# Attention by pairs of heads: the queries' second copy for the bodies alone and ahead of the loads, the short ends written by ScalarE

### Which function is being tuned?

```python
def attention(q, k, v, tau):                       # (4, 8, 576, 64) each
    scores = np.matmul(q, k.transpose(0, 1, 3, 2)) / 8
    thresh = scores.max(-1, keepdims=True) - tau   # tau = 0.02
    scores = np.where(scores >= thresh, scores, -1e9)
    p = np.exp(scores - scores.max(-1, keepdims=True))
    return np.matmul(p / (p.sum(-1, keepdims=True) + 1e-9), v)

def reference(q, k, v, tau, moe, moe2):
    x = attention(q, k, v, tau)                    # then to (4, 576, 512)
    x = x.transpose(0, 2, 1, 3).reshape(4, 576, 512)
    # every row goes to one of 8 experts: argmax of x @ w_gate, or the expert
    # of the row before where sigmoid(x @ w_local) >= 0.5
    x = p[e] * (np.maximum(x @ w1[e], 0) @ w2[e])  # 512 -> 1024 -> 512
    xn = layer_norm(x) * g_ln
    return x + np.maximum(xn @ w_ch1, 0) @ w_ch2   # 512 -> 2048 -> 512
```

### What does the change do?

`second_copy` waits for the first four of a pair's six high parts (keys and queries of both heads) and no longer for all six, and copies 512 columns per head where it copied 576. The 64 tail columns are written to the other half of the partitions by ScalarE: a second `activation` from the same bank in `high_tails`, for every pair but the first, whose copies ScalarE made before and makes now. SyncE's loop is put in another order: within pair `hp`, the values of `hp + 1`, then the second copy of `hp + 1`, then the raw queries and keys of `hp + 2`, then the store of pair `hp - 1`. Before, it was the raw queries and keys, the second copy, the values, the store.

```diff
@@ -419,9 +419,9 @@
                     sp.dma_start(v_tail[rows, par, cols], pair[h, BODY:S, :]).then_inc(s_v[par], 16)
 
             def second_copy(hp, par):
-                sp.wait_ge(s_xhi, (hp + 1) * HI_STEPS)
-                sp.dma_start(q1T[B_ROWS, par, 0:S].bitcast(F32), q1T[A_ROWS, par, 0:S].bitcast(F32)).then_inc(s_dup[par], 16)
-                sp.dma_start(q1T[A_ROWS, par, TAIL_B:].bitcast(F32), q1T[B_ROWS, par, TAIL_B:].bitcast(F32)).then_inc(s_dup[par], 16)
+                sp.wait_ge(s_xhi, hp * HI_STEPS + 4)
+                for to, of, cols in ((B_ROWS, A_ROWS, slice(0, BODY)), (A_ROWS, B_ROWS, slice(BODY_B, BODY_B + BODY))):
+                    sp.dma_start(q1T[to, par, cols].bitcast(F32), q1T[of, par, cols].bitcast(F32)).then_inc(s_dup[par], 16)
 
             def store_pair(hp, par):
                 sp.wait_ge(s_x, (hp + 1) * NU)
@@ -455,17 +455,30 @@
                                  ).then_inc(s_small, 16)
             load_expert(0, 0)
             load_expert(0, 1)
-            with sp.Fori(1, HP // 2) as g:
-                for par in range(2):
-                    hp = g * 2 + par
-                    sp.wait_ge(s_xfull, (hp - 1) * len(PREP))
-                    load_heads(sp, q_h, q_raw, hp, par)
-                    load_heads(sp, k_h, k_raw, hp, par)
-                    second_copy(hp - 1, 1 - par)
-                    sp.wait_ge(s_pv, (hp - 1) * NU)
-                    load_v(hp, par)
-                    store_pair(hp - 2, par)
+            def load_qk(hp, par):
+                sp.wait_ge(s_xfull, (hp - 1) * len(PREP))
+                load_heads(sp, q_h, q_raw, hp, par)
+                load_heads(sp, k_h, k_raw, hp, par)
+
+            def values(hp, par):
+                sp.wait_ge(s_pv, (hp - 1) * NU)
+                load_v(hp, par)
+
+            def during(hp, par):
+                values(hp + 1, 1 - par)
+                second_copy(hp + 1, 1 - par)
+                load_qk(hp + 2, par)
+                store_pair(hp - 1, 1 - par)
+
+            load_qk(2, 0)
+            second_copy(1, 1)
+            with sp.Fori(0, (HP - 4) // 2) as g:
+                during(g * 2 + 1, 1)
+                during(g * 2 + 2, 0)
+            during(HP - 3, 1)
             second_copy(HP - 1, 1)
+            values(HP - 1, 1)
+            store_pair(HP - 3, 1)
             for half in range(2):
                 sp.wait_ge(w_sp[half], 1)
                 load_expert(1, half)
@@ -1039,6 +1052,8 @@
                 rows, _, tail = HEADS[h]
                 act.wait_ge(s_xfull, filled(hp, "tails") + 1)
                 act.copy(kT[rows, par, h, BODY:S], bank[rows, K_TAIL])
+                if bank is bankx:
+                    act.activation(q1T[HEADS[1 - h][0], par, tail], bank[rows, Q_TAIL], ACT.Copy, scale=SCALE)
                 act.activation(q1T[rows, par, tail], bank[rows, Q_TAIL], ACT.Copy, scale=SCALE).then_inc(s_xhi, 1)
 
             def high(hp, use, par, bank, h):
```

### What did one profiled run look like?

How to read it: one execution, slowest core, us unless ns; L and a number is a source line. 1 busy time by engine, 2 the same in 40 slices (tenths; PEclk the granted TensorE clock), 3 DMA queues, 4 the chain that set the end, 5 groups by cost and what they waited for, 6 DMA issues and landing times.

```text
span 1194.1 us, 21348 instructions
## 1 busy us (share of the span) xinstructions
PE 1074.3 (90%) x6850; PEld 939.9 (79%) x6851; DVE 515.1 (43%) x1314; ACT 391.4 (33%) x726; POOL 452.1 (38%) x572
## 2 busy tenths in 40 slices
PE   6778887888877966999999999999999999999996
PEld 5667776777766855888888888798998989898995
DVE  7666676777776764232222323461221303132110
ACT  6555566666665661111111211241110202011110
POOL 3444454533322326669678998020101000010000
PEclk9888888888888986999999999999999999999999
DMA  7222222222222325874545554210101001010000
GB/s 218 60 55 50 49 49 49 56 53 52 60 62 64 114 77 165 325 239 160 187 137 176 195 185 142 76 37 9 45 9 45 1 18 35 18 35 9 18 1 26
DMA packets 111522, 100.36 MB, mean 84 GB/s; under 512 B 81728, under 2 KB 81728, under 8 KB 110976
## 3 DMA queue, kind: packets, MB, share of 16 engines
q1 hardware_dynamic: 98496, 71.01, 19.9%
q0 software_dynamic: 4880, 16.00, 4.2%
q10 hardware_dynamic: 8112, 12.89, 3.4%
HBM read 73.43 MB, written 22.03 MB: 80 GB/s over the span
## 4 chain that ended last, share of the span: by engine, by line
PE 68%; issue 12%; DVE 6%; SPq 6%; POOL 4%; DMA 3%; ACT 1%; DVEq 0%; POOLq 0%
PE scores L974 6%; PE scores L972 6%; PE scores L973 6%; PE scores L886 4%; PE scores L888 4%; PE ptr L886 4%; PE scores L887 4%; PE ptr L888 4%; PE ptr L887 4%; PE bankx L886 3%; PE pvo L886 3%; PE bankx L888 3%; PE pvo L888 3%; PE pvo L887 3%; PE bankx L887 3%
## 5 line engine op out<-in xcount | busy, mean ns | idle before, releaser
L1190 DVE TENSOR_SCALAR_CACHE_REDUCE s_neg<-scores 128x576 f32<-128x576 f32 x144 | 107.7, 748 | 109.4 <-PE scores L753 108.0
L696 POOL DMA_INDIRECT out<-xm x18 | 17.7, 986 | 357.1 <-DVE xm L1503 357.1
L519 POOL TENSOR_TENSOR thr<-tau_sb,negm 128x1 f32<-128x1 f32 x144 | 61.6, 428 | 203.6 <-DVE s_neg L1190 202.2
L1163 ACT ACTIVATE hTc<-scores 128x384 fp32r<-128x384 f32 x96 | 46.9, 491 | 254.1 <-PE scores L974 249.1
L973 PE MATMUL scores<-xnT,w_hl 128*128 128x384 f32 x384 | 129.3, 337 | 0.0
L974 PE MATMUL scores<-xnT,w_hl 128*128 128x384 f32 x384 | 129.3, 337 | 0.0
L972 PE MATMUL scores<-xnT,w_hl 128*128 128x384 f32 x384 | 129.3, 337 | 0.0
L626 POOL TENSOR_TENSOR w_hl<-w_raw,w_hl 128x4096 fp32r<-128x4096 f32 x14 | 126.8, 9056 | 1.1
L1017 ACT COPY pT<-ptr 128x512 f32<-128x512 f32 (+1 forms) x144 | 92.5, 642 | 101.9 <-PE ptr L764 82.8
L1010 ACT ACTIVATE e_sb<-s_neg,negm 128x576 f32<-128x576 f32 x144 | 111.9, 777 | 20.6 <-DVE s_neg L1190 17.9
L752 PE MATMUL scores<-kT,q1T 128*128 128x288 f32 x320 | 110.3, 360 | 3.5 <-ACT q1T L1053 3.5
(11 more groups left out here) (223 smaller groups left out, 2357.9 us busy)
## 6 DMA issues: line engine op xcount, KB each, us to landing
w_raw<-in_moe_w SPq DMA_DIRECT2D x16, 2048.0 KB, 9.6
w_raw<-in_moe_w_ch SPq DMA_DIRECT2D x4, 2048.0 KB, 8.9
y_sorted<-y_sb ACTq DMA_DIRECT2D x25, 256.5 KB, 3.7
x_sorted<-ring SPq DMA_DIRECT2D x23, 256.0 KB, 5.6
xg<-x_sorted ACTq DMA_DIRECT2D x23, 256.0 KB, 5.9
q1T<-q1T SPq DMA_DIRECT2D x30, 144.0 KB, 2.4
q_raw<-in_q SPq DMA_DIRECT2D x32, 128.0 KB, 2.4
v_raw<-in_v SPq DMA_DIRECT2D x32, 128.0 KB, 2.3
```

Source lines behind the costliest of these rows:

```text
L1190: dve.tensor_scalar(s_neg[:, i % 3, :].rearrange("p (a c) -> p a c", a=2), scores[:, (par + i) % 2, :, 0:HALF], -1.0, None, ALU.mult, ALU.min,
```

### How long did it take before?

| what | value |
|---|---|
| median time, 3 runs (lowest to highest) | 1193.95 us (1193.92 to 1194.28) |
| the profiled execution's own time, its span | 1196.28 us, 1194.1 us |
| TensorE matmul busy over the span | 1074.3 us (90%) |
| VectorE, ScalarE, GpSimd busy | 515.1, 391.4, 452.1 us |
| granted TensorE clock, mean of the span | 0.946 |
| attention, in the trace | about 20 to 440 us |
| DMA `q1T<-q1T`, SyncE | x30, 144.0 KB, 2.4 us to landing |
| DMA `q_raw<-in_q`, SyncE | x32, 128.0 KB, 2.4 us to landing |

### What happened to the run time?

Faster: a run takes 8.0% less time than it did.

| | before | after |
|---|---|---|
| median time | 1194.12 us | 1099.47 us |
| ratio, 95% interval | | 0.9203 [0.9181, 0.9225] |
| span of the profiled execution, clock | 1194.1 us, 0.946 | 1099.5 us, 0.983 |

A forecast was written before the change was run, and what follows sets the result against it. TensorE was taken to set attention's pace except at its waits. 27.0 - 5.0 - 2.4 = 19.6 us per pair, raised to 21.3, saved 5.7 over 14.5 pairs, about 83 us: 1111 us, range 1098 to 1128.

The forecast's parts named there:

- The wait for the copy would vanish: Attention, before each next pair's first scores: TensorE's wait, 65.0 us over 14 pairs, goes, with about 3 us to spare.
- the loads would follow at about their old time: SyncE's loads of raw queries and keys, now behind the copy, keep about their old time; data needed only next pair.
- release by the queries' bodies: Second copy of the queries: tied to two bodies ScalarE writes at 320.81, it can be issued near 322.
- the place ahead of the loads: SyncE's program: the copy goes ahead of six raw loads, begun at 299.75, that had put it at 303.62.
- The half clock behind each wait: Attention, 4.80 us behind each wait at clock 0.50: should take about half, up to 2.4 us more saved per pair.
- The mis-sized term: Attention's time per pair: 21.3 us instead of 19.6, for VectorE's packing, ScalarE's busy time and two more short copies.
- The count: Attention: number of pairs that gain, taken as 14.5 at 5.7 us each, about 83 us.
- The stages behind attention: Everything after attention starts earlier and keeps its length.
- The strongest way to the other side: SyncE reaches raw loads or values late; a new 5 us wait replaces the old: about 1198 us, chance of slower 0.02.

### Why was the prediction right, and where its sizes were off?

The main cause: before, TensorE stood for about 5 us ahead of thirteen of the sixteen pairs of heads until the second copy of the queries had landed, and SyncE issued that copy late, because six load issues (3.9 us, 299.75 to 303.62), and ahead of them a store, stood before it in its program. With the copy put ahead of those loads and nothing else changed, the kernel took 1108.92 us against 1196.14 us, ratio 0.9269; with the whole new order of DMAs, the store behind the loads too, but the old copy, 1100.77 us, ratio 0.9202, the same as the whole change (1099.47 against 1194.12 us, ratio 0.9203).

- **The wait for the copy would vanish.** It did: the 14 waits between 60 and 440 us, 65.0 us in all, are gone, and only the earliest of the kernel's 15 stays (3.98 us before, 4.3 us after). The copy is issued at 250.36 us and its data wanted at 257.31, 6.95 us later, where 3.1 us are enough: 3.8 us to spare where about 3 were forecast. That the loads would follow at about their old time was wrong, and harmless: before, their first issue came 4.7 us after ScalarE had written the queries' bodies (322.02 to 326.74 us), and after the change it comes 1.5 us after (250.34 to 251.79 us), since the store went behind them.
- **Two reasons for that were named together: release by the queries' bodies, and the place ahead of the loads.** Only the place counts. With the early release, the shorter copy and ScalarE's short ends, but in the old order, the kernel took 1195.92 us, ratio 0.9999 [0.9987, 1.001], and TensorE still waited 4.87 us. With the new order and the copy held until all six high parts were there, TensorE started 3.1 us after the issue, without a wait.
- **The half clock behind each wait would go too, up to 2.4 us a pair.** Right, and nearly at its full size. Before, 4.80 us behind the wait ran at a granted clock of 0.50, which is 1.2 GHz; afterwards all of attention between 50 and 300 us runs at 1.00, 2.4 GHz. With the wait left in place but filled with 32 matmuls, the clock stayed at 1.00 behind all but two of the waits, and the period, from one pair's copy to the next, fell from 27.28 to 25.05 us: 2.23 us a pair, and 1169.29 against 1196.14 us in all.
- **The mis-sized term: a pair was put at 21.3 us, since VectorE, busy 18.59 us of it, couldn't be packed fully by a queue two tiles deep.** It measured 20.12 us. The sum without that allowance was 27.0 - 5.0 - 2.4 = 19.6 us, so 1.7 us was put on the other engines. With the measured terms the sum is 27.28 - 4.95 - 2.23 = 20.10 us (27.0 was the length of one stretch, a little under the mean period): next to nothing was lost to the other engines. In a pair of 19.99 us TensorE is busy 19.38 us and VectorE 18.47 us: VectorE does fill up, and TensorE sets the pace.
- **The count was off the other way.** The saving was put on 14.5 pairs. The 14 waits had been read as 14 pairs of about 5 us. Thirteen were, and these pairs gain in full; the last wait, of a copy with no loads ahead of it, was 0.67 us with the clock at 1.00 behind it, and the earliest, 4.3 us, stays. 13 x 7.16 us (27.28 - 20.12) = 93.1 us, where 14.5 x 5.7 = 83 us was forecast. Of the error of 11.5 us (1111 against 1099.47), a saving too small by 1.46 us on each of 13 pairs makes +19.0 us, and 1.5 pairs too many make -8.6 us; about 1 us is left over. So two errors partly cancelled, and that is luck: with the count right, the forecast saving of 5.7 us a pair would have given about 1120 us, 20 us too slow.
- **The stages behind attention would shift and keep their length.** They did: from the last product of attention to the end it is 755.8 us before and 754.9 us after.
- **The strongest way to the other side, a new wait of 5 us from loads or values that come late,** didn't come: no wait for a raw load or a value stands among TensorE's.

The Trainium skill, in "TensorE: Matmul & The Clock Gate", section "🎯 Why this matters for your kernels", shows a loop with a long DMA wait ahead of each burst of matmuls as one in which TensorE loses its clock and runs the next burst cold. The traces agree and put a price on it: behind pauses of 5 us the granted clock was 0.50, behind pauses of 0.7 to 1.0 us it was 1.00, and behind the two pauses of 2.08 and 1.84 us that the 32 matmuls had left, it was 0.62 and 0.55 in the mean of the next 4.50 and 3.70 us.

### What carries over to other kernels?

Where an engine waits for a small DMA, look first at what stands ahead of it in the issuing engine's program, waits and issues both, and at when the data was ready: the copy took 2.4 us to land, before and after, and moving its issue was worth 8%. Test the place and the release apart, since a change that does both tells nothing of either. And price a pause of TensorE with the stretch behind it: here 4.93 us of idleness cost 7.16 us, and filling the pause with useless matmuls alone gave 2.23 us back.

### What was not expected of the hardware?

- The clock was not lowered by pauses of up to 1.0 us that came once in every pair: with the copy moved alone, the stretches ahead of and behind such a pause both stood at 1.00. Pauses of about 2 us did lower it: with the wait filled by added matmuls, the work behind the pauses of 2.08 and 1.84 us ran at 0.62 and 0.55.
- What held the copy back was SyncE's issuing of other DMAs, not their transfers: six loads took SyncE 3.9 us to issue, longer than one of them takes to land (2.4 us). In the kernel after, TensorE is busy 96 to 97% and VectorE 91 to 95% of attention between 50 and 300 us, so that little is left there but work.
